# Order of loads and TensorE work in the opening of an attention and two-MLP kernel

**Trace summary.** How to read it: one execution, slowest core, us unless ns; L and a number is a source line. 1 busy time by engine, 2 the same in 40 slices (tenths; PEclk the granted TensorE clock), 3 DMA queues, 4 the chain that set the end, 5 groups by cost and what they waited for, 6 DMA issues and landing times.

```text
span 872.9 us, 21813 instructions
## 1 busy us (share of the span) xinstructions
PE 854.0 (98%) x9328; PEld 689.1 (79%) x9328; DVE 398.4 (46%) x584; ACT 287.7 (33%) x515; POOL 276.0 (32%) x272
## 2 busy tenths in 40 slices
PE   7889999999999999999999999999999999999998
PEld 3556878888888888888888888878888888888886
DVE  1465777655565555555556356423132222313221
ACT  2444444333333333423332233222221322222212
POOL 2543656554555555555544233310000000000000
PEclk9999999999999999999999999999999999999999
DMA  8687454332223221422120034020201001020000
GB/s 249 192 260 235 137 142 129 105 111 74 74 70 116 72 87 53 142 74 83 42 97 4 6 111 133 9 73 2 73 1 36 37 2 71 0 73 1 37 1 36
DMA packets 28096, 70.95 MB, mean 81 GB/s; under 512 B 4145, under 2 KB 9457, under 8 KB 26769
## 3 DMA queue, kind: packets, MB, share of 16 engines
q1 hardware_dynamic: 28000, 69.56, 25.6%
HBM read 57.36 MB, written 11.01 MB: 78 GB/s over the span
## 4 chain that ended last, share of the span: by engine, by line
PE 94%; DMA 2%; SPq 1%; issue 1%; ACT 1%; DVE 1%; ACTq 0%
PE bank L297 15%; PE bank L298 15%; PE bank L299 15%; PE more_score_banks L297 8%; PE more_score_banks L298 8%; PE more_score_banks L299 7%; PE score_banks L595 4%; PE bank L614 4%; PE score_banks L299 4%; PE score_banks L298 4%; PE score_banks L297 4%; PE bank L703 3%; PE score_banks L626 1%; PE bank L659 1%; DMA q<-q_columns 1%
## 5 line engine op out<-in xcount | busy, mean ns | idle before, releaser
L1070 POOL TENSOR_TENSOR g_lo<-g,g_hi 128x512 fp32r<-128x512 f32 x96 | 128.1, 1335 | 197.5 <-ACT g_hi L1199 197.1
L1199 ACT CAST g_hi<-g 128x512 fp32r<-128x512 f32 x96 | 59.7, 621 | 299.1 <-DVE g L957 299.1
L955 DVE TENSOR_SCALAR g<-bank,alpha_sb 128x512 f32<-128x512 f32 x96 | 72.0, 750 | 178.6 <-PE bank L299 178.6
L999 DVE TENSOR_TENSOR ab<-a_sb,bank 128x512 f32<-128x512 f32 x48 | 33.0, 688 | 186.2 <-PE bank L299 126.2
L297 PE MATMUL bank<-x_hi,w_in_hi 128*128 128x512 f32 x288 | 112.7, 391 | 0.3 <-DVE x_lo L911 0.3
L298 PE MATMUL bank<-x_lo,w_in_hi 128*128 128x512 f32 x288 | 112.2, 390 | 0.0
L299 PE MATMUL bank<-x_hi,w_in_lo 128*128 128x512 f32 x288 | 112.0, 389 | 0.0
L1018 POOL TENSOR_TENSOR k_decayed<-k_decayed,products 112x512 f32<-112x512 f32 x60 | 72.4, 1207 | 75.1 <-PE score_banks L595 60.7
L297 PE MATMUL more_score_banks<-g_hi,w_out_hi 128*128 128x512 f32 x192 | 80.2, 418 | 0.0
L298 PE MATMUL more_score_banks<-g_lo,w_out_hi 128*128 128x512 f32 x192 | 75.3, 392 | 0.0
L299 PE MATMUL more_score_banks<-g_hi,w_out_lo 128*128 128x512 f32 x192 | 74.9, 390 | 0.0
(11 more groups left out here) (106 smaller groups left out, 1580.9 us busy)
## 6 DMA issues: line engine op xcount, KB each, us to landing
k_and_decay<-k_and_decay_columns SPq DMA_DIRECT2D x11, 896.0 KB
v_sets_sb<-v_sets SPq DMA_DIRECT2D x12, 768.0 KB, 5.2
q<-q_columns SPq DMA_DIRECT2D x12, 448.0 KB, 6.3
v_sets_sb<-v_sets SPq DMA_DIRECT2D x12, 384.0 KB, 4.9
v_rows_sb<-v_rows SPq DMA_DIRECT2D x12, 384.0 KB, 3.6
first_mlp_out<-x_out SPq DMA_DIRECT2D x18, 256.0 KB, 2.4
x_lo<-first_mlp_out SPq DMA_DIRECT2D x6, 768.0 KB, 4.8
out<-out_sb SPq DMA_DIRECT2D x18, 256.0 KB, 2.2
```

Source lines behind the costliest of these rows:

```text
L955: dve.tensor_scalar(t, h_bank[:, :], 0.0, alpha_sb[:, f:f + 1], ALU.min, ALU.mult).then_inc(s_neg, 1)
L999: dve.tensor_tensor(ab[f % 2][:, :], a_sb[f % 2][:, :], b_bank[f % 2], ALU.mult).then_inc(s_ab, 1)
L1070: pool.tensor_tensor(g_lo[n % RING][:, :], g[n % 2][:, :], g_hi[n % RING][:, :].bitcast(F32), ALU.subtract).then_inc(s_glo, 1)
L1199: act.copy(g_hi[n % RING][:, :], g[n % 2][:, :]).then_inc(s_ghi, 1)
```

**Starting point.**

| what | value |
|---|---|
| time, median of 3 | 874.18 us (873.16 to 875.5) |
| profiled execution, own time | 874.94 us |
| profiled execution, span | 872.9 us |
| TensorE busy | 854.0 us, 98% |
| VectorE busy | 398.4 us, 46% |
| ScalarE busy | 287.7 us, 33% |
| GpSimd busy | 276.0 us, 32% |
| DMA | 70.95 MB, mean 81 GB/s |
| one GpSimd update of k (L1018), 60 of them | mean 1207 ns |
| one VectorE update of a first-MLP block (L955) | mean 750 ns |

**Reference program.**

```python
# attention: q, k, v, alpha (4, 8, 768, 48)
for t in range(S):
    state = alpha[:, :, t, :, None] * state + einsum('bhd,bhe->bhde', k[:, :, t], v[:, :, t])
    y[:, :, t] = einsum('bhd,bhde->bhe', q[:, :, t], state)
x = y as (3072, 384)
# first MLP: w_in (384, 2048), w_out (2048, 384)
h = x @ w_in
x = (maximum(h, 0) + alpha * minimum(h, 0)) @ w_out
# second MLP: w1, w2 (384, 1024), w3 (1024, 1024), w_out (1024, 384)
out = ((x @ w1) * (x @ w2) @ w3) @ w_out
```

**Patch.**

- The attention data of unit 0 (k, q, decay) are loaded first, then the pieces of `w3` and `w_out`.
- No `w3` product stands ahead of the first visit. All but the last ten stand behind visits, `W3_AT[s]` behind visit s; seven follow the last visit and three the first MLP block, as before. The first 16 products still alternate between row blocks 0 and 1.
- Loads are issued when loads ahead of them have landed (`s_kb`, `s_first_w`, `s_vlow` and so on), where before they were issued at points of the computation (`s_rect`, `s_pv`, `s_tr`).
- TensorE begins with multiplications of zeroed tiles: 50 of 8 columns and 16 of 64 columns.

```diff
-W3_FIRST = W3_PAIR + 4
-W3_AT = [0, 3, 3, 2, 4, 4, 4, 4, 2, 3, 3, 4, 2]
+W3_AT = [0, 4, 6, 6, 4, 4, 5, 5, 4, 4, 4, 4, 4]
+WARM_UP = [(50, 8), (16, 64)]
...
-            for n, (k0, k1) in enumerate(W3_PIECES):
+            def load_piece(n):
+                k0, k1 = W3_PIECES[n]
                 for m in range(2):
                     sp.dma_start(w3_sb[m][:, k0:k1, :]..., w3t[m, :, P * k0:P * k1])\
                       .then_inc(s_first_w[n], 16)
                 sp.dma_start(w_out2_sb[:, k0:k1, :]..., w_out2[:, DM * k0:DM * k1])\
                   .then_inc(s_first_w[n], 16)
+
             sp.dma_start(kb_sb[0:ROWS, 0, :], kb[0, :, 0:WIDTH]).then_inc(s_k0, 16)
+            load_q(0)
             sp.dma_start(kb_sb[0:ROWS, 1, :], kb[0, :, WIDTH:2 * WIDTH]).then_inc(s_kb, 16)
-            load_q(0)
-            load_w3(2)
+            load_piece(0)
+            load_piece(1)
+            sp.wait_ge(s_k0, 16)
             sp.dma_start(masks_sb..., masks).then_inc(s_masks, 16)
             load_v_low(0)
+            sp.wait_ge(s_kb, 16)
+            load_piece(2)
+            sp.wait_ge(s_first_w[1], 48)
+            load_piece(3)
             sp.dma_start(ident[:, :], identity).then_inc(s_const, 16)
             sp.dma_start(alpha_sb[:, :], alpha).then_inc(s_const, 16)
-            sp.wait_ge(s_rect, 2)
+            sp.wait_ge(s_vlow, 16)
+            load_kb(1)
+            sp.wait_ge(s_first_w[2], 48)
+            load_piece(4)
+            sp.wait_ge(s_first_w[3], 48)
             load_first(0)
...
+            def warm_up():
+                pe.wait_ge(s_zero, 1)
+                zeros = scores[0][:, :, :, :].rearrange("p a b c -> p (a b c)")
+                for count, width in WARM_UP:
+                    for n in range(count):
+                        pe.matmul(wp_bank[0][0:X3, 0:width], zeros[:, 0:X3], zeros[:, 0:width], start=True, stop=True)
+
-            def w3_product(m, kk):
+            def w3_product(n):
+                m, kk = (n % 2, n // 2) if n < W3_PAIR else divmod(n, F2)
...
-            for kk in range(F2):
-                w3_product(0, kk)
-                w3_product(1, kk)
-            for n in range(W3_PAIR, W3_FIRST):
-                w3_product(*divmod(n, F2))
-            done = W3_FIRST
+            warm_up()
+            done = 0
             for s in range(EARLY):
                 attention_pe(pe, s // VISITS, s % VISITS)
                 for n in range(done, done + W3_AT[s]):
-                    w3_product(*divmod(n, F2))
+                    w3_product(n)
                 done += W3_AT[s]
```

More of the change, by code:

```diff
@@ L455, in sp_program @@
+            load_piece(2)
+            sp.wait_ge(s_first_w[1], 48)
+            load_piece(3)
             sp.dma_start(ident[:, :], identity).then_inc(s_const, 16)
             sp.dma_start(alpha_sb[:, :], alpha).then_inc(s_const, 16)
-            sp.wait_ge(s_rect, 2)
-            load_first(0)
-            load_w3(3)
[L460 to L465, removed]
-            load_w3(4)
@@ L467, in sp_program @@
[L467 to L472, removed]
+            sp.wait_ge(s_vlow, 16)
[3 more added lines that the diff above has]
+            sp.wait_ge(s_first_w[3], 48)
+            load_first(0)
+            load_v_high(0)
+            sp.wait_ge(s_kb, 32)
+            load_q(1)
+            sp.wait_ge(s_first_w[4], 48)
+            load_v_rows(0)
@@ L473, in sp_program @@
+            sp.wait_ge(s_vhigh, 16)
+            load_w3(2)
+            sp.wait_ge(s_q[1], 16)
+            load_w_in(0)
+            sp.wait_ge(s_vrow, 16)
+            load_v_low(1)
+            sp.wait_ge(s_w3[2], 16)
+            load_w3(3)
+            store_wp(0)
+            sp.wait_ge(s_stage[0], 16)
+            load_w_in(1)
+            store_wp(1)
+            sp.wait_ge(s_vlow, 32)
+            load_w3(4)
+            sp.wait_ge(s_w3[0], 16)
             load_v_high(1)
             load_v_rows(1)
-            load_w3(5)
@@ L476, in sp_program @@
-            sp.wait_ge(s_qs, 1)
+            sp.wait_ge(s_vhigh, 32)
             load_kb(2)
             load_q(2)
+            load_w_out(0)
+            store_wp(2)
             move_last_pair(0)
[L480 to L485, removed]
+            load_w3(5)
+            sp.wait_ge(s_q[0], 32)
             load_w_in(2)
             store_wp(3)
+            sp.wait_ge(s_pv, LEVELS + 4)
@@ L488, in sp_program @@
+            load_v_low(2)
+            load_w3(6)
             sp.wait_ge(s_tr, 4)
-            load_v_low(2)
-            load_w3(7)
             load_v_high(2)
             load_first(1)
+            store_wp(4)
+            load_w3(7)
             load_v_rows(2)
-            store_wp(4)
+            sp.wait_ge(s_vhigh, 48)
             load_w_out(1)
+            store_wp(5)
             load_kb(3)
@@ L498, in sp_program @@
             load_q(3)
-            store_wp(5)
             load_w_in(3)
@@ L802, in pe_program @@
                     if i == 0 and f == 0:
-                        for kk in range(F2 - W3_LAST, F2):
-                            w3_product(F2 - 1, kk)
+                        for n in range(F2 * F2 - W3_LAST, F2 * F2):
+                            w3_product(n)
                     for u, k in visits_in(i, f):
@@ L1219, in act_program @@
             q_left(act, 0, 0)
-            made, copied = W3_FIRST, W3_FIRST // F2
-            for m in range(copied):
-                copy_wp(m)
+            made, copied = 0, 0
             for s in range(EARLY):
@@ L1228, in act_program @@
                 made += W3_AT[s]
-                while copied < made // F2:
+                while made >= W3_PAIR and copied < made // F2:
                     copy_wp(copied)
```

**After the run.** Run time stayed within half a per cent, down by 0.47%.

The kernel takes 869.17 us (median of 4, 868.55 to 870.2) against 873.9 us before in the same comparison: ratio 0.9953, 95% interval 0.9933 to 0.9973. The profiled execution has a span of 867.3 us, before 872.9 us.

What follows compares the result with a forecast made beforehand. TensorE, busy in 98% of the span, was taken as the bound. The opening's 1 us and 2.2 us from later waits start the first MLP 3.2 us earlier, so 874.2 becomes 871.0 us, range 864.5 to 877.

Steps and rivals of the forecast that it cites:

- The two terms of the sum: Ahead of the first MLP: the opening loses 1 us less than before, and later idle time gives 2.2 us.
- What the opening gains or loses comes through to the end: From the first MLP on TensorE hardly waits, so time won or lost before it, at 84.46 us, reaches the end.
- The opening loses some 9.7 us, 1 us less than before: At the start: 8.2 us lost until second-level scores end at about 9.3 us, then about 1.5 us idle; before, 10.7 us.
- About 1.5 us stays idle: Levels 2 and 3 of the opening: four products cover 2.8 us of their updates, about 1.5 us stays uncovered.
- The multiplications by zeros ... keep the clock up: At TensorE's start: the multiplications by zeros fit into the wait for data and hold the clock; no size given.
- 2.2 us from there: Later waits before the first MLP, roughly 8 us: more filler mostly hides about 3 us of vector work, winning 2.2 us.
- The 2.63 us under 'issue' and its like I leave: Before the first MLP: the 2.63 us "issue" wait and similar waits were left out of the expected gain.
- The feared case: Several visits: loads issued at landings come late, slow clock follows, kernel ends at 878 us; slower by over 0.3%: 0.16.

Runs made afterwards that it cites:

- run 344: Not a follow-up run: the kernel before had executed 344 matmul records up to the wait before 36.15 us.

**Why the prediction was right, and which of its terms were off.**

The main cause of the gain is the order of work: the twenty products of `w3` with `w_out`, which stood ahead of all attention, now stand behind it, with the attention data loaded first. Fourteen more than before stand between visits, and six more between the last visit and the first MLP (eleven, where there were five). They cost the same 13.9 us, but attention starts under the loads, and TensorE loses less between the later visits. The dividing point in what follows is the visit k = 2 of unit 0, the second one with work for TensorE. With the products' own time taken off, the stretch from that visit to the first MLP went from 30.3 us to 24.0 us, while the stretch before it grew from 11.8 us to 13.4 us. The first MLP starts 4.7 us earlier (79.74 us in place of 84.46 us), and the kernel takes 869.17 us in place of 873.9 us.

The two other parts of the change carry nothing that can be measured. Without the multiplications by zeros the kernel took 869.75 us (ratio to the kernel before 0.9954). With the loads issued at their old points, but in the new order at the start, it took 870.0 us (ratio 0.9959). These two traces split the same way: 15.0 and 14.5 us ahead of the dividing point, 21.9 and 22.5 us behind it.

That the place of the products matters is supported by one more run: with six of them moved from between the later visits to behind the last one it took 872.77 us, ratio 0.998. Its interval (0.9961 to 1.0) overlaps that of the whole change, but in its trace the changed stretch takes 42.4 us, against 36.6 to 38.9 us in the three traces of the new order. How much of the gain belongs to the attention data being first in the queue, and how much to the place of the products, was not separated further: the products can't go behind early visits unless the data are there early.

The prediction was 871.0 us, from 3.2 us won ahead of the first MLP; 4.7 us were won. The direction held, and so did the idea that most is won between the later visits. The two terms of the sum were both off, in opposite directions, so that the number came close is in part luck. By point:

- "What the opening gains or loses comes through to the end": held, to within a microsecond. The 4.7 us at the first MLP's start stand beside 4.7 us of measured time and 5.6 us of span. From the first MLP to the end all eight traces take 787.6 to 789.3 us.
- "The opening loses some 9.7 us, 1 us less than before": this term missed, in size and sign. Up to the dividing point the opening is 1.6 us longer. The data came later than estimated from the rates (k seen at 5.4 us for 4.5, q at 7.1 for 6, decay at 8.7 for 7.5), and the first GpSimd update took 2.0 us, not the mean of 1.2 us, so the second level ran at 11.06 us where 9.3 us had been its end.
- "About 1.5 us stays idle" at levels 2 and 3: it did not, but the four products there took 4.54 us in place of 2.78 us at the lower clock, which costs about the same, 1.8 us.
- "The multiplications by zeros ... keep the clock up": missed. They ended at 7.57 us, the first scores took 1.13 us, TensorE then idled for 2.42 us, and the clock fell to 0.50 at about 12.2 us. Leaving them out changed nothing that can be measured; put alone ahead of the old order they gave 876.36 us, ratio 1.0023.
- "2.2 us from there" for the later waits: this is the term that was mis-sized most. 6.3 us were won there. The waits in the traces fell from 7.6 us to 4.2 us, that is 3.4 us, of which 1.5 us are "issue" waits (idle time that nothing in the profile explains). Another 1.5 us is one stretch at the lower clock: before, two products took 2.86 us behind a 2.63 us wait under "issue". The remaining 1.4 us is spread over the visits and not named.
- "The 2.63 us under 'issue' and its like I leave": missed. Up to the first MLP those waits fell from 4.7 us to 3.2 us, and one of 0.75 us at 123 us, in the first MLP, is gone as well. Whether the new place of the products shortened them is open: with TensorE's program unchanged and only the loads issued at their old points, one of them was 1.70 us in place of 0.67 us and another, of 1.20 us, was not there.

The misses of the opening and of the later waits have opposite signs, +2.6 us (1.6 lost where 1 was to be won) and -4.1 us, and so the sum was off by only 1.5 us.

The feared case, loads that reach TensorE late because they are issued at landings, did not occur: TensorE has no wait for a DMA from 12 us to the first MLP, and old or new issue points made no difference (870.0 against 869.17 us, each compared with the kernel before).

That what is lost downstream decides, and not the start of attention, is seen from the other side too. With ScalarE's first two copies of the product moved ahead of those of k and q in the old kernel, attention started 2.2 us earlier and the time stayed at 874.35 us, ratio 0.9999 (0.9981 to 1.0016).

**What to carry to other kernels.**

Work that can stand anywhere (here a product of two weights) was worth more between and behind the steps of a dependent chain than ahead of it: price it by what the stretch that it moves into loses now, the waits under "issue" and the low clock behind them included, and expect the opening itself to win nothing (here it lost 1.6 us). Work of no use ahead of the first data is worth little if one more wait follows, as the 2.42 us here. One trace is one draw: visit k = 2 of unit 0 started at 16.2 us in the kernel after, at 17.3 us with the old issue points and at 17.8 us without the zeros, and the median times still lie within 0.9 us. When fillers are moved, look at every in-order engine for what stands behind the wait that now comes late: with all counts set back to the old ones, copies behind such waits held TensorE up for 3.7 and 4.0 us, and the kernel took 884.42 us.

**What the runs showed of the hardware.**

The waits under "issue" come at regular places in TensorE's instruction stream. Up to the waits before 36.15, 52.92, 60.42 and 123.54 us the kernel before had run 344, 722, 847 and 1,979 matmul records; in the kernel before with ScalarE's copies made first they stood behind 344, 596, 847, 1,100 and 1,979. The distances are multiples of about 126 matmul records, each with its weight load, so about 252 instructions. Not every such place has a wait: 596 and 1,100 have none in the first of these kernels. The same place cost 2.63 us and 2.64 us in these two kernels, TensorE's stretches of which (the kernel before, then the one with the copies first) give the same count at the wait:

```profile
0.00:59.00 59.00, 48.42 (x847) 0.97 0.79 241
```

```profile
0.00:57.00 57.00, 46.07 (x847) 1.00 0.83 249
```

A wait can stand in the middle of a series of equal products, which no semaphore explains. The page "Runtime: NRT & Kernel Launch" of the Trainium skill, section "Instruction fetch mechanics", says that an engine's instruction memory is refilled in blocks of 256 instructions by a DMA queue of its own. The distances agree, which makes fetches the likely cause; no run tested it. It also calls the cost of crossing a block mostly hidden; here a wait at such a place was up to 2.64 us. The two longest stood behind dense attention matmuls of 64 columns, while data moved at 313 and 332 GB/s; but a wait of 1.70 us stood beside 215 GB/s, and one of 1.1 us beside 413 GB/s, so the data rate alone doesn't give the length.

The clock fell at or behind idle stretches of 2.3 to 2.6 us, and of 1.19 and 0.79 us close together (the kernel with the copies first, 0.54 from 70 to 72 us, then 0.50), sometimes with a delay: in the kernel after TensorE idled until 11.06 us, and the granted clock fell at about 12.2 us, when it was at work again. Whether it falls isn't sure either: the kernel with the copies first idled 2.64 us at 55 to 57.6 us, and two products behind it took 1.56 us, near full speed. The page "TensorE: Matmul & The Clock Gate", section "Part 1: The HAM clock gate", of the Trainium skill says that the gate has two levels and isn't in step with the kernel's work, so that the moment of a change varies from run to run; these traces agree. The granted clock of a trace's first microseconds is to be read with the durations beside it: in the kernel without the zeros it shows 1.00 from 10 to 20 us, while four products took 5.07 us there in place of 2.78 us.
